# Transposing attention probabilities by sixteen 64x64 products, placed before the scores

**Profile.** The page is one execution under the profiler, slowest core; times in us unless marked ns, Lnnn a source line. Parts: engine busy times, 40 slices in busy tenths (PEclk is TensorE's granted clock), DMA queues, the critical chain, the costliest instruction groups (busy, mean ns, idle before and its releaser), DMA issues.

```text
span 886.0 us, 14842 instructions
## 1 busy us (share of the span) xinstructions
PE 875.7 (99%) x5848; PEld 828.9 (94%) x5848; DVE 676.1 (76%) x887; ACT 503.7 (57%) x769; POOL 381.4 (43%) x444
## 2 busy tenths in 40 slices
PE   8999999999999999999999999999999999999998
PEld 7899999999999999999999998999999999999996
DVE  5677865666666666665565989998999899988887
ACT  5656654444444444454444787786676676665662
POOL 0330244989899999979993033200111011100000
PEclk9999999999999999999999999999999999999999
DMA  9985201222222222242211300002000200000002
GB/s 189 216 188 114 62 26 54 66 58 62 72 72 72 72 72 67 66 119 72 72 48 49 101 7 1 1 14 82 1 1 1 95 1 1 0 1 36 37 36 108
DMA packets 104262, 53.40 MB, mean 60 GB/s; under 512 B 58880, under 2 KB 95744, under 8 KB 104192
## 3 DMA queue, kind: packets, MB, share of 16 engines
q1 hardware_dynamic: 104192, 52.45, 22.3%
HBM read 47.71 MB, written 4.72 MB: 59 GB/s over the span
## 4 chain that ended last, share of the span: by engine, by line
PE 80%; POOL 9%; DVE 4%; ACT 3%; DMA 2%; issue 2%; SPq 0%; DVEq 0%; ACTq 0%; POOLq 0%
PE ps L606 33%; PE ps L833 20%; PE ps L657 17%; POOL w L462 6%; PE ps L524 3%; DMA w<-in_moe_w_b 1%; DVE tmp L1499 1%; DMA tmp<-in_moe_w_b 1%; PE ps L587 1%; PE ps L594 1%; PE ps L595 1%; PE ps L599 1%; PE ps L753 1%; PE ps L561 1%; PE ps L757 1%
## 5 line engine op out<-in xcount | busy, mean ns | idle before, releaser
L606 PE MATMUL ps<-x_hi,w 128*128 128x384 f32 x864 | 230.6, 336 | 0.7 <-DVE tmp L1518 0.3
L833 PE MATMUL ps<-w,g_hi 128*128 128x512 f32 x576 | 177.6, 391 | 0.0
L606 PEld LDWEIGHTS ps<-x_hi,w 128*128 128x128 f32 x864 | 157.0, 188 | 3.2 <-DVE tmp L1518 0.7
L475 POOL TENSOR_TENSOR w<-w 128x512 fp32r<-128x512 f32 x32 | 47.5, 1491 | 231.4 <-ACT w L986 231.4
L606 PE MATMUL ps<-x_lo,w 128*128 128x384 f32 x432 | 144.7, 335 | 0.0
L657 PE MATMUL ps<-x_hi,w 128*128 128x384 f32 x480 | 133.9, 334 | 0.0
L606 PE MATMUL ps<-g_hi,w 128*128 128x384 f32 x480 | 127.0, 335 | 2.4 <-POOL w L469 2.3
L833 PEld LDWEIGHTS ps<-w,g_hi 128*128 128x128 f32 x576 | 107.4, 188 | 21.0 <-ACT g_hi L1223 0.4
L833 PE MATMUL ps<-w,g_lo 128*128 128x512 f32 x288 | 112.1, 392 | 0.0
L462 POOL TENSOR_TENSOR w<-w 128x256 fp32r<-128x256 f32 x112 | 87.5, 816 | 50.9 <-ACT w L973 49.8
L1376 DVE TENSOR_TENSOR y<-y,ps 128x384 f32<-128x384 f32 x120 | 64.2, 550 | 54.1 <-PE ps L606 54.0
(11 more groups left out here) (125 smaller groups left out, 1640.6 us busy)
## 6 DMA issues: line engine op xcount, KB each, us to landing
w<-in_moe_w_out SPq DMA_DIRECT2D x32, 256.0 KB, 3.2
out<-y SPq DMA_DIRECT2D x18, 256.0 KB, 2.0
y<-in_q SPq DMA_DIRECT2D x16, 256.0 KB, 4.4
y<-in_k SPq DMA_DIRECT2D x16, 256.0 KB, 4.7
y<-in_v SPq DMA_DIRECT2D x16, 256.0 KB, 5.0
w<-in_moe_w_a SPq DMA_DIRECT2D x16, 256.0 KB, 4.1
w<-in_moe_w_b SPq DMA_DIRECT2D x16, 256.0 KB, 4.5
w<-in_moe_w_in SPq DMA_DIRECT2D x16, 256.0 KB, 4.1
```

Source lines behind the costliest of these rows:

```text
L475: nc.gpsimd.tensor_tensor(w2_at(w, fp, LO, i), w2_at(w32, fp, LO, i), w2_at(w, fp, HI, i), ALU.subtract).then_inc(w2_ready, 1)
L606: last = nc.tensor.matmul(dst, left, right, start=n == 0, stop=n == 3 * len(pairs) - 1)
L833: last = nc.tensor.matmul(out_bank(n), left[:, 2 * (m % 2) + e, u * P:(u + 1) * P], w[:, slot2(fp), right, DC * HALF + e * D:DC * HALF + ( ...
```

**Old kernel.**

| what | value |
|---|---|
| time, median of 3 runs | 887.55 us (885.63 to 887.62) |
| the profiled execution, its own time | 887.79 us |
| its span in the trace | 886.0 us, granted TensorE clock 1.000 |
| TensorE matmul busy | 875.7 us, 99% of the span |
| VectorE / ScalarE / GpSimd busy | 676.1 / 503.7 / 381.4 us |
| 72 to 86 us, busy of 14 us | TensorE 14.00, VectorE 11.13, ScalarE 8.64 |
| chain that ended last | TensorE 80%, GpSimd 9%, VectorE 4%, ScalarE 3% |

**Computes.**

```python
# q, k, v: (4, 8, 576, 64); chunk = 64
scores = scale * matmul(q_c, k_c^T)                # 64x64 for each chunk and head
attn = exp(scores - max); attn = attn / (sum(attn) + 1e-9)
x = matmul(attn, v_c)                              # -> (2304, 512)
x = ((x @ w_a) * (x @ w_b)) @ w_out                # d_ff 1536
h = x @ w_in                                       # d_ff 2048
out = (P(h) / (Q(h) + 1e-6)) @ w_out2              # P cubic, Q quadratic in |h|
```

**Change tried.** The transposition of the probabilities of units 5 to 16 is done by sixteen 64x64 products with a quarter of the identity, instead of four 128x128 transposes. The results go into the upper halves of banks 3 and 5 (the two chunks of a unit apart), where before they filled bank 5. On TensorE the transposition now stands between the product with v and the scores. On ScalarE the copy of the transposed probabilities stands ahead of the rounding of x, which also waits for these products; the transposition of q waits for the copy, as it writes bank 3.

```diff
--- before.py
+++ after.py
@@ -165,6 +165,16 @@
         def x_bank(u):
             return 1 if u < RING else SC if u == RING else QT
 
+        ATTN_BANKS = (QT, AT)
+
+        def quartered(u):
+            return 2 * RING - 1 <= u < UNITS - 1
+
+        def raw_attnT(u):
+            if quartered(u):
+                return ps[:, QT:AT + 1:AT - QT, D // 2:D].rearrange("p s (r n) -> p r s n", n=CH)
+            return ps[:, AT, :].rearrange("p (r s n) -> p r s n", r=HP, s=2)
+
         def raw_x(u):
             return ps[:, x_bank(u):x_bank(u) + 2, 0:D // 2].rearrange("p c (r q) -> p r c q", q=CH)
 
@@ -530,6 +540,7 @@
                     pe.wait_ge(qT_copied, u)
                 if u > 2 * RING:
                     pe.wait_ge(x_ready, u - RING + 1)
+                    pe.wait_ge(attnT_copied, u - 1)
                 transposes(QT, qk_raw(u % RING)[0]).then_inc(qT_done, 1)
 
             def transpose_k(u):
@@ -566,7 +577,18 @@
                 pe.wait_ge(attn_done, u + 1)
                 if u > 0:
                     pe.wait_ge(attnT_copied, u)
-                transposes(AT, attn).then_inc(attnT_done, 1)
+                if not quartered(u):
+                    transposes(AT, attn).then_inc(attnT_done, 1)
+                    return
+                for r in range(HP):
+                    to = slice(D // 2 + r * CH, D // 2 + (r + 1) * CH)
+                    for sh in range(2):
+                        rows = slice(sh * CH, (sh + 1) * CH)
+                        for cc in range(2):
+                            at = slice((2 * r + cc) * CH, (2 * r + cc + 1) * CH)
+                            last = nc.tensor.matmul(ps[cc * CH:(cc + 1) * CH, ATTN_BANKS[sh], to],
+                                                    attn[rows, at], ident[rows, rows], start=True, stop=True)
+                last.then_inc(attnT_done, 1)
 
             def times_v(u):
 
@@ -882,14 +904,14 @@
             for p in range(2, PERIODS - 2):
                 t, r = divmod(p, UPT)
                 times_v(p + 2)
+                transpose_attn(p + 3)
                 scores(p + 4)
-                transpose_attn(p + 3)
                 merged_half(t, r, 0)
                 transpose_qk(p + 5)
                 merged_half(t, r, 1)
             times_v(UNITS - 3)
+            transpose_attn(UNITS - 2)
             scores(UNITS - 1)
-            transpose_attn(UNITS - 2)
             merged_half(MERGED - 1, 1, 0)
             merged_half(MERGED - 1, 1, 1)
             times_v(UNITS - 2)
@@ -951,7 +973,7 @@
                 act.wait_ge(attnT_done, u + 1)
                 if u > 0:
                     act.wait_ge(av_done, u)
-                nc.scalar.copy(attnT, ps[:, AT, :].rearrange("p (r s n) -> p r s n", r=HP, s=2)).then_inc(attnT_copied, 1)
+                nc.scalar.copy(attnT, raw_attnT(u)).then_inc(attnT_copied, 1)
 
             def exp(u):
                 act.wait_ge(sub_done, u + 1)
@@ -959,6 +981,8 @@
 
             def round_x(u):
                 act.wait_ge(av_done, u + 1)
+                if quartered(u + 1):
+                    act.wait_ge(attnT_done, u + 2)
                 nc.scalar.copy(x_unit(x_hi, u), raw_x(u)).then_inc(x_hi_done, 1)
 
             def round_w(n, i):
@@ -1040,10 +1064,10 @@
             copy_b(1)
             for p in range(2, PERIODS - 1):
                 t, r = divmod(p, UPT)
+                copy_attn(p + 3)
                 round_x(p + 2)
                 if r > 0:
                     first_g(G1 * t + r - 1)
-                copy_attn(p + 3)
                 if p == 9:
                     round_w(0, 0)
                     round_t(0, T1)
```

**Forecast.** The prediction took TensorE to bound the kernel where the change acts. A gain of 1.9 us, less 1.2 us for late attn, left 0.7 us: 886.9 us, range 885.2 to 889.0.

**Effect.** Run time went up by 0.85%.

The changed kernel took 894.1 us (median, 892.38 to 896.09) beside 886.69 us for the kernel before (four runs; the table before has three of them): a ratio of 1.0085 (95% interval 1.0059 to 1.011). It is slower by some 7.4 us, where 886.9 us, within 0.3% of the kernel before, was forecast as the likeliest.

A forecast was written before the change was run, and what follows sets the result against it.

The forecast's parts named there:

- the cost of the later rounding: On ScalarE, rounding of x starts about 0.75 us later, delaying VectorE's next attn by that less what its idle time absorbs.
- The size of the new products: On TensorE, sixteen products take about 0.23 us, half of 0.46 us, where the four transposes took 0.39 us.
- the gain of 1.9 us: TensorE's saving from shorter products: 0.16 us a period over the 12 units concerned, much of it expected to be lost.
- The loop over attn: Loop from attn over ScalarE and VectorE to the next attn sets many periods: 0.1 us each, 1.2 us in all.
- The number of changes between 128x128 and 64x64 forms: On TensorE, the 64x64 and 128x128 products still change over the same number of times.
- Later stages passed it on: The remaining gain of 0.7 us passes through later stages, as the chain runs from TensorE's work of this stage into them.

**Why the prediction was wrong.**

The main cause of the 7.4 us: ScalarE rounds x, and after it g, about 1 us later in each period, and TensorE waits for both. The change makes ScalarE copy the transposed probabilities first and makes the rounding wait for the new products. The rounding starts about 1.72 us after the product with v instead of 0.76 us, the first feed-forward product of each new tile waits 0.86 us for x (four times, 3.4 us), and g costs 1.5 us more: 4.9 of the 7.7 us by which the attention stage grew. With only that move in ScalarE's order made in the kernel before, and nothing else changed, the time rose by 11.0 us, with waits of 1.40 us for x. With ScalarE's order put back in the changed kernel (the copy then also waiting until VectorE had read x), the wait for x fell from 0.86 to 0.43 us, that for g went but for 0.1 us, and the attention stage was 4.9 us longer than before instead of 7.7. The times agree but don't settle it alone: by the intervals of the ratios the excess was 3.1 to 7.0 us instead of 5.2 to 9.8.

**The prediction looked for the cost of the later rounding at the wrong reader.** It had the rounding start 0.75 us later (it was 0.96, the rest being the length of the new products: with eight of them left out it was 0.72), and followed that only over VectorE to the next attn, needed a period later. It did not ask who else reads the rounded x, and so put that at nothing. The next work of TensorE does read it: at the start of a tile the first product waits for the unit just rounded. In the trace before, that rounding ended at 85.18 and the product began at 85.30. This margin of at most 0.12 us was to be seen before the change, and no row that the prediction used had it.

**The size of the new products was wrong.** The prediction took the "x32" of the product with v for 32 products, and halved 0.46 us for sixteen to get 0.23 us. The code has 4 x 2 x 2 = 16 of them: each fp32 product of 64x64 shows as two weight loads and two matmuls (with the change the matmuls of the trace rise from 5848 to 6184, by 12 x (32 - 4)). Sixteen new ones are the same number and took 0.46 us, more than the 0.39 us of the four transposes. So the gain of 1.9 us was a loss of 0.8 us. Four 128x128 fp32 transposes show four weight loads, one each. The Trainium skill (TensorEngine Tiling (Array Packing), Restrictions and Gotchas) says that column tiling excludes the transpose mode for fp32 input, which would be why the quarters are ordinary products; no run here tried transposes in quarters. This mistake did not decide the outcome: with eight of the products left out, so that they took 0.24 us as forecast, the kernel was still 4.1 us slower than before, and the wait for x was 0.86 us as ever.

**The loop over attn was right in kind.** The prediction priced the next attn coming too late at 0.1 us a period, 1.2 us in all; the trace has 2.0 us, in six of the twelve periods, up to 0.75 us. The transposition wants attn 0.46 us after the product with v, where it was 1.09 us. In the kernel before, attn was ready up to 0.65 us after that product in this loop, in four of the periods too late for 0.46 us. Had it come as before, these four would have waited some 0.4 us in all (an estimate from the ends of its normalisation in the trace before: 0.55, 0.51, 0.65 and 0.56 us after the product with v); it came later, up to 1.16 us after. How the 2.0 us split between the earlier demand and the later rounding was not separated. With the rounding put first these waits were 2.3 us, not fewer, and why stays open.

**The number of changes between 128x128 and 64x64 forms did not rise**, as was said. The weight loads idle 0.25 us ahead of the product with v in both kernels, and the scores still hold the stream 0.63 us where 128x128 work follows them (74.07 to 74.70 in the changed kernel, 77.55 to 78.18 before).

**Later stages passed it on.** The stage grew by 7.7 us, the span by 6.4 us and the median by 7.4 us; nothing later gave much back.

**What to carry to other kernels.**

When a change delays an instruction on an engine that is not the bottleneck, list every reader of what it writes and read the margin of each from the trace, the nearest first: here the bottleneck itself read it 0.12 us after it was done. Add up, too, what a shared bank costs in waits: here the new products went into a bank that ScalarE reads x from, the program made the rounding wait for them, and even with ScalarE's old order it began 1.28 us after the product with v, where it was 0.76 us before. And count the operations in the code before dividing a time by a count of the trace.

**What the runs showed of the hardware.**

An fp32 product of 64x64 shows as two loads and two matmuls: sixteen held the weight-load stream for 0.46 us and eight for 0.24 us, while four 128x128 transposes, which move the same data, held it for 0.39 us. So dividing the transposition into products of a quarter of the size, on all four combinations of the halves of the input and output partitions, saved no time in this kernel.
